# Mixture-of-experts rows kept dense in expert order through the feed-forward stage and scattered by token at its end

## What was changed

Five things change together.

- The gate is computed for each chunk in the attention stage (`top_logit`, `exps`, `row_gate`) and multiplies the row x as it is copied out of PSUM (`rows_out`); the gate is positive, so it passes through relu and both products.
- Each expert tile is stored at the first row that its expert has not filled yet, in order, so that the next tile overwrites the padding; the stores wait for one another. A 385th column carries the token's number. y_rows thus holds 3072 dense rows in expert order.
- The feed-forward stage takes those rows in their order with plain loads. Nothing drains between the stages: the first four tiles of rows are loaded during the last expert tiles, two are transposed before the last tile's second product and two in its middle.
- `ff_out` has the roles of its operands exchanged: g is the stationary operand and w_out moves. A step has 12 matmuls of 384 columns where it had 9 of 512.
- The result leaves row by row: ACT and DVE copy four banks, and POOL scatters each to the token numbers with an indirect DMA. Before, one DMA for each block stored the transposed result.

```diff
             def rows_out(n, use, slot, fresh):
-                act.wait_ge(s.x_posed_a, n + 1)
+                act.wait_ge(s.gate_done, n + 1)
                 if not fresh:
                     act.wait_ge(s.x_out[slot], 16 * use)
-                act.activation(xt[slot][...], ps_x[:, :, 0:2 * DH], ACT.Copy).then_inc(s.xt_done, 1)
+                act.activation(xt[slot][...], ps_x[:, :, 0:2 * DH], ACT.Copy, scale=gate[slot][:, :]).then_inc(s.xt_done, 1)
+            def exps(n, slot, fresh):
+                act.wait_ge(s.max_done, n + 1)
...
+                act.activation(l_exp[slot][:, 0:E], lgt[...n...], ACT.Exp, bias=l_max[slot][:, :]).then_inc(s.exps_done, 1)
+            def top_logit(n, slot, fresh):
+                dve.wait_ge(s.log_done, n + 1)
...
+                dve.tensor_reduce(l_max[slot][:, :], lgt[...n...], AX.X, ALU.max, negate=True).then_inc(s.max_done, 1)
+            def row_gate(n, slot, fresh):
+                dve.wait_ge(s.exps_done, n + 1)
...
+                dve.tensor_reduce(l_sum[slot][:, :], l_exp[slot][:, :], AX.X, ALU.add).then_inc(s.sum_done, 1)
+                dve.wait_ge(s.sum_done, n + 1)
...
+                dve.reciprocal(gate[slot][:, :], l_sum[slot][:, :]).then_inc(s.gate_done, 1)
                     next_state(b, c)
                     if not (fresh and c == 0):
                         logits(n - 1)
+                        top_logit(n - 1, (c + 1) % 2, fresh and c < 3)
                     own_term(n, (NC // 2) * b + c // 2, c % 2)
+                    if not (fresh and c == 0):
+                        row_gate(n - 1, (c + 1) % 2, fresh and c < 3)
                     x_columns(n, c % 2, fresh and c < 2)
...
-            def a_out(i, slot):
+            def a_out(i, slot, stored):
+                row = act.value_load(tile_start[0:1, bass.ds(i, 1)], min_val=0, max_val=N)
                 act.wait_ge(s.ye_done, i + 1)
-                act.dma_start(y_rows[bass.ds(i * P, P), :], ye[slot][:, :]).then_inc(s.ye_out[slot], 16)
+                act.wait_ge(s.ye_out[1 - slot], 16 * stored)
+                act.dma_start(y_rows[bass.ds(row, P), :], ye[slot][:, :]).then_inc(s.ye_out[slot], 16)
...
+            i = SLOT_TILES - 1
+            up(i, 0, False)
+            down(i - 1, 1, False)
+            h_pose(i, 0, False)
+            rows_T(0, 0, 0, True)
+            rows_T(1, 1, 0, True)
+            down(i, 0, False, rows_between=True)
-            pe.wait_ge(s.ye_done, SLOT_TILES)
-            pe.wait_ge(s.xlo_done, NI)
-            pe.wait_ge(s.ye_out[0], 16 * ((SLOT_TILES + 1) // 2))
-            pe.wait_ge(s.ye_out[1], 16 * (SLOT_TILES // 2))
-            pe.drain().then_inc(s.moe_pe_end, 1)
...
-                for k in range(KD):
-                    cols = slice(P * k, P * k + P)
-                    out = bank[5 + k][:, :]
-                    pe.matmul(out, wout_hi[:, f, cols], ghi[f % GS][:, :], start=(f == 0), stop=False)
-                    pe.matmul(out, wout_hi[:, f, cols], glo[f % GS][:, :], start=False, stop=False)
-                    last = pe.matmul(out, wout_lo[:, f, cols], ghi[f % GS][:, :], start=False, stop=(f == KF2 - 1))
+                for u in range(SUB):
...
+                    rows = slice(P * u, P * u + P)
+                    to = bank[OUT_BANKS[u]][:, 0:D]
+                    pe.matmul(to, ghi[f % GS][:, rows], wout_hi[:, f, :], start=(f == 0), stop=False)
+                    pe.matmul(to, ghi[f % GS][:, rows], wout_lo[:, f, :], start=False, stop=False)
+                    last = pe.matmul(to, glo[f % GS][:, rows], wout_hi[:, f, :], start=False, stop=(f == KF2 - 1))
...
+            def scatter(b, par, u):
...
+                pool.indirect_dma_start(out, bass.IndirectOffsetOnAxis(ap=out_ids[:, par, u:u + 1], axis=0), ob[u][:, :], None).then_inc(s.out_in[u], 16)
```

More of the change, by code:

```diff
@@ L50 @@
 GS = 4
-Y_STEPS = (2, 4, 6, 8)
+Y_STEPS = (4, 6, 8, 10)
+DY = D + 1
+OUT_BANKS = (0, 3, 4, 5)
 PART = KD * F1
@@ L138, in build @@
         aged = at("aged", [P, G, 2, DH], F32)
+        l_max = two(at, "l_max", [P, 1])
+        l_exp = two(at, "l_exp", [P, E + 1])
+        l_sum = two(at, "l_sum", [P, 1])
+        gate = two(at, "gate", [P, 1])
         att_end = at_end()
@@ L207, in build @@
         wout_raw = ff("wout_raw", [P, KF2, D], F32)
[L208 to L215, removed]
+        yf = [ff(f"yf{i}", [P, DY], F32) for i in range(SUB)]
+        x2hi = [ff("x2hi0", [P, KD, BT], F32R)]
+        x2lo = [ff("x2lo0", [P, KD, BT], F32R)]
+        assert ff_end() <= big_end() + 4 * D * NI
+        gs, gs_end = arena(nc, big_end() + 4 * D * NI)
+        he = two(gs, "he", [P, BT])
+        gf = two(gs, "gf", [P, BT])
+        ghi = [gs(f"ghi{i}", [P, BT], F32R) for i in range(GS)]
+        glo = [gs(f"glo{i}", [P, BT], F32R) for i in range(GS)]
+        ob = [gs(f"ob{i}", [P, D], F32) for i in range(SUB)]
+        assert gs_end() <= x_h_end
         last_raw, last_raw_end = arena(nc, raws_at)
         win_raw = last_raw("win_raw", [P, KD, F2], F32)
-        assert ff_end() <= raws_at and last_raw_end() == raws_end()
+        assert last_raw_end() == raws_end()
+        later_x, later_x_end = arena(nc, raws_at)
+        x2hi.append(later_x("x2hi1", [P, KD, BT], F32R))
+        x2lo.append(later_x("x2lo1", [P, KD, BT], F32R))
+        assert later_x_end() <= raws_end()
         bank = [ctx.enter_context(nc.psum_tensor(f"bank{i}", [P, 512], F32)) for i in range(8)]
@@ L314, in build @@
             ye_out = [sem("ye_out0"), sem("ye_out1")]
-            yg_in = [sem(f"yg_in{i}") for i in range(SUB)]
+            yf_in = [sem(f"yf_in{i}") for i in range(SUB)]
+            out_in = [sem(f"out_in{i}") for i in range(SUB)]
             x_out = [sem("x_out0"), sem("x_out1")]
@@ L408, in _, with load_y @@
             sp.dma_start(wout_raw[:, :, :], w_out.rearrange("(k p) d -> p k d", p=P)).then_inc(s.wout_in, 16)
[L411 to L414, removed]
+            def load_y(b, u):
+                sp.wait_ge(s.y_posed, SUB * b - SUB + u + 1)
+                sp.wait_ge(s.out_id_done, SUB * b - SUB + u + 1)
+                sp.dma_start(yf[u][:, :], y_rows[bass.ds((SUB * b + u) * P, P), :]).then_inc(s.yf_in[u], 16)
+            for slot in range(2):
+                sp.wait_ge(s.ye_out[slot], 16 * ((SLOT_TILES + 1 - slot) // 2))
+            with sp.Fori(1, NB) as b:
+                for u in range(SUB):
+                    load_y(b, u)
+            for u in range(SUB):
+                sp.wait_ge(s.out_in[u], 16 * NB)
         @block.gpsimd
@@ L518, in expert_split @@
                 for part in range(2):
-                    pool.wait_ge((s.x_posed, s.down_done)[part], done + 1)
+                    pool.wait_ge((s.up_done, s.down_done)[part], done + 1)
                     pool.sem_inc(s.pool_turn, 1)
@@ L524, in expert_split @@
                           s.split_lo, PIECES)
-            for i in range(NI):
+            for i in range(SLOT_TILES):
                 gather(i)
@@ L541, in _, with block_lows @@
                 split(win_hi[:, :, cols], win_lo[:, :, cols], win_raw[:, :, cols], 2 * PIECES * 2 + 2 * (E - 2) + q + 1, s.win_done, 1)
[L544 to L560, removed]
+            def block_lows(b, par, first, second):
                 for f in range(KF2):
@@ L567, in block_lows @@
                     pool.tensor_tensor(glo[f % GS][:, :], gf[f % 2][:, :], ghi[f % GS][:, :].bitcast(F32), ALU.subtract).then_inc(s.g_lo, 1)
[L568 to L576, removed]
+                    if not first and 2 <= f < 2 + SUB:
+                        scatter(b - 1, 1 - par, f - 2)
+            def scatter(b, par, u):
+                if u % 2:
+                    pool.wait_ge(s.ob_v, SUB // 2 * b + u // 2 + 1)
+                else:
+                    pool.wait_ge(s.ob_a, SUB // 2 * b + u // 2 + 1)
+                pool.sem_inc(s.pool_turn, 1)
+                pool.wait_ge(s.out_id_done, SUB * b + u + 1)
+                pool.sem_inc(s.pool_turn, 1)
+                pool.indirect_dma_start(out, bass.IndirectOffsetOnAxis(ap=out_ids[:, par, u:u + 1], axis=0), ob[u][:, :], None).then_inc(s.out_in[u], 16)
+            block_lows(0, 0, True, False)
+            with pool.Fori(0, (NB - 2) // 2) as j:
+                block_lows(2 * j + 1, 1, False, False)
+                block_lows(2 * j + 2, 0, False, False)
+            block_lows(NB - 1, 1, False, False)
+            for u in range(SUB):
+                scatter(NB - 1, 1, u)
         @block.vector
@@ L827, in _, with out_id, x2_low @@
                     v_hT(i, slot, False)
[L828 to L839, removed]
+            def out_id(b, par, u, fresh):
+                dve.wait_ge(s.yf_in[u], 16 * b + 16)
+                if not fresh:
+                    dve.wait_ge(s.out_in[u], 16 * b - 16)
+                    dve.sem_inc(s.dve_turn, 1)
+                dve.tensor_copy(out_ids[:, par, u:u + 1], yf[u][:, D:DY]).then_inc(s.out_id_done, 1)
+            def x2_low(b, par, u, fresh):
+                m = SUB * b + u
```

(113 more changed lines are left out.)

156 lines of the change are left out of this document (92 added, 64 removed).

## What the kernel has to compute

```
y = recurrent attention(r, k, v, w, u)          # per head: out = r (state + u k v), state = w state + k v
x = y as (3072 tokens, 384 channels)
logits = x @ w_gate; e = argmax(logits)          # 8 experts, one for each token
gate = 1 / (sum(exp(logits - max)) + 1e-9)
out[t] = gate[t] * (relu(x[t] @ w1[e]) @ w2[e])  # w1 384x1024, w2 1024x384
h = out @ w_in; g = h if h > 0 else exp(h) - 1   # w_in 384x2048
result = g @ w_out                               # w_out 2048x384
```

## The kernel as it stood

| | before |
|---|---|
| time, median of 3 | 927.49 us (926.98 to 928.53) |
| profiled execution, its own time | 930.06 us |
| its span | 928.3 us |
| PE busy | 858.8 us (93%) |
| DVE busy | 381.8 us (41%) |
| ACT busy | 248.8 us (27%) |
| POOL busy | 415.1 us (45%) |

### Profiler output for the unedited kernel

How to read it: one execution, slowest core, us unless ns; L and a number is a source line. 1 busy time by engine, 2 the same in 40 slices (tenths; PEclk the granted TensorE clock), 3 DMA queues, 4 the chain that set the end, 5 groups by cost and what they waited for, 6 DMA issues and landing times.

```text
span 928.3 us, 15850 instructions
## 1 busy us (share of the span) xinstructions
PE 858.8 (93%) x5027; PEld 744.4 (80%) x5027; DVE 381.8 (41%) x735; ACT 248.8 (27%) x504; POOL 415.1 (45%) x314
## 2 busy tenths in 40 slices
PE   4998997547999999999996899999999999999997
PEld 4998996337999999999996588888888888888885
DVE  7888896602333333333332445333233223233221
ACT  2333331001222122222211334322323323323322
POOL 8655662473676364471700243343343342443332
PEclk9999999577999999999999799999999999999999
DMA  5987994452424232407000100000100100100000
GB/s 164 256 246 231 262 261 151 146 154 52 143 97 162 85 110 79 153 18 291 24 18 31 30 25 9 35 26 9 43 18 10 42 26 0 42 25 0 35 0 35
DMA packets 46276, 82.34 MB, mean 89 GB/s; under 512 B 6416, under 2 KB 21648, under 8 KB 45840
## 3 DMA queue, kind: packets, MB, share of 16 engines
q1 hardware_dynamic: 37632, 64.51, 21.8%
q0 software_dynamic: 3584, 11.01, 4.4%
q10 hardware_dynamic: 5008, 6.11, 1.8%
HBM read 66.08 MB, written 15.53 MB: 88 GB/s over the span
## 4 chain that ended last, share of the span: by engine, by line
PE 72%; issue 14%; SPq 5%; POOL 3%; DVE 3%; DMA 1%; ACT 1%; POOLq 0%; ACTq 0%; DVEq 0%; PEldq 0%
PE bank L1152 10%; PE bank L1154 10%; PE bank L1153 10%; PE bank L1228 5%; PE bank L1230 5%; PE bank L1229 5%; PE bank L1242 5%; PE bank L1244 5%; PE bank L1243 5%; PE bank L1177 3%; POOL glo L567 2%; PE bank L1053 2%; PE bank L1093 1%; PE bank L1083 1%; PE bank L1076 1%
## 5 line engine op out<-in xcount | busy, mean ns | idle before, releaser
L567 POOL TENSOR_TENSOR glo<-gf,ghi 128x512 fp32r<-128x512 f32 x96 | 124.1, 1293 | 242.3 <-ACT ghi L997 242.2
L1012 ACT ACTIVATE he<-bank 128x512 f32<-128x512 f32 x96 | 57.4, 598 | 265.3 <-PE bank L1230 265.3
L1228 PE MATMUL bank<-x2hi,win_hi 128*128 128x512 f32 x288 | 115.1, 400 | 1.8 <-DVE x2lo L842 1.8
L1242 PE MATMUL bank<-ghi,wout_hi 128*128 128x512 f32 x288 | 112.3, 390 | 1.2 <-POOL glo L567 1.2
L1230 PE MATMUL bank<-x2hi,win_lo 128*128 128x512 f32 x288 | 113.3, 393 | 0.0
L1229 PE MATMUL bank<-x2lo,win_hi 128*128 128x512 f32 x288 | 113.2, 393 | 0.0
L1244 PE MATMUL bank<-ghi,wout_lo 128*128 128x512 f32 x288 | 112.2, 390 | 0.0
L1243 PE MATMUL bank<-glo,wout_hi 128*128 128x512 f32 x288 | 112.1, 389 | 0.0
L853 DVE TENSOR_SCALAR he<-he 128x512 f32<-128x512 f32 x96 | 40.9, 426 | 162.1 <-ACT he L1012 162.1
L1152 PE MATMUL bank<-w_sb,hThi 128*128 x248 | 88.1, 355 | 15.4 <-issue 13.6
L1153 PE MATMUL bank<-w_sb,hThi 128*128 x248 | 85.4, 344 | 1.6 <-issue 1.6
(11 more groups left out here) (173 smaller groups left out, 1486.0 us busy)
## 6 DMA issues: line engine op xcount, KB each, us to landing
w_raw_up<-w SPq DMA_DIRECT2D x12, 768.0 KB, 5.5
w_raw_down<-w SPq DMA_DIRECT2D x12, 768.0 KB, 6.6
w_raw<-w SPq DMA_DIRECT2D x24, 256.0 KB, 4.6
y_rows<-ye ACTq DMA_DIRECT2D x31, 192.0 KB, 2.4
k_in<-kT SPq DMA_DIRECT2D x48, 96.0 KB, 3.2
r_in<-rT SPq DMA_DIRECT2D x48, 96.0 KB, 3.4
kn_in<-kn SPq DMA_DIRECT2D x24, 192.0 KB, 3.7
vT_in<-vT SPq DMA_DIRECT2D x48, 96.0 KB, 3.2
```

What stands on the lines that cost most here:

```text
L567: pool.tensor_tensor(glo[f % GS][:, :], gf[f % 2][:, :], ghi[f % GS][:, :].bitcast(F32), ALU.subtract).then_inc(s.g_lo, 1)
L1012: act.activation(he[f % 2][:, :], bank[3 + f % 2][:, :], ACT.Exp).then_inc(s.exp_done, 1)
L1228: pe.matmul(bank[3 + f % 2][:, :], win_hi[:, k, cols], x2hi[par][:, k, :], start=(k == 0), stop=False)
L1242: pe.matmul(out, wout_hi[:, f, cols], ghi[f % GS][:, :], start=(f == 0), stop=False)
```

## Timing with the edit

New time over old: 0.9952, so close to no change.

| | before | after |
|---|---|---|
| time, median of 5 | 927.65 us (926.98 to 928.91) | 922.87 us (922.53 to 924.05) |
| profiled execution, its own time | 930.06 us | 923.88 us |
| its span | 928.3 us | 921.2 us |

The ratio of the times is 0.9952, with a 95% interval of 0.9940 to 0.9963: faster by 4.8 us, where 11.5 us had been forecast. The profiled execution of the kernel before lies 2.4 us above its median and the one after 1.0 us, so the difference of the spans, 7.1 us, is larger than that of the times.

The account below looks back on a forecast made before the run. TensorE was taken to bound all stages touched: 927.5 - 16 (change of stages) + 4 (`ff_out`) + 1 (end) - 1 (routing) + 0.5 (gate) = 916 us, between 909 and 924 us 8 times in 10.

Parts of the forecast that it names:

- this gain at about 16 us: Change of stages: of 23.3 us between last expert matmul and first `ff_out`, about 16 us are saved.
- the three `ff_in` steps that remain and one split: Change of stages: 27 needed matmuls, 6.1 us, plus about 1 us for the first high and low split.
- the cost of the feed-forward steps: `ff_out`: 12 matmuls take 2.09 us where 9 took 2.04, 0.05 us more in 96 steps, about 4 us.
- a fixed part for each of more matmuls: `ff_out`: the columns stay the same; the extra 0.05 us a step pays a fixed part for each matmul.
- four scatters in place of one transfer: End of the kernel: four scatters issued one by one make it about 1 us longer.
- 0.5 us for the gate: Attention stage: three small VectorE operations and a ScalarE round trip, partly hidden, cost 0.5 us in all.
- The rival that VectorE would make TensorE wait: Attention stage: VectorE, 80% busy, delays TensorE 0.8 us in 24 chunks, 19 us, giving 935 us; slower had chance 0.05.
- The routing: Between its tables and the first tile: the softmax steps go, about 1 us less.

## Looking back

### Why the forecast had the direction and not the size

The forecast was 916 us, 11.5 us less than before; measured were 922.87 us, 4.8 us less.

**Main cause.** The kernel is 4.8 us faster because TensorE no longer stands still between the expert stage and the feed-forward stage. From the last `down` matmul to the first `ff_out` the traces show 23.3 us before and 7.2 us after, 16.2 us less. With the rows again loaded and transposed only after the last expert tile, and all else as changed, the kernel took 936.06 us, 13.2 us more than the changed kernel and 0.92% more than the kernel before. The prediction had put this gain at about 16 us, from the three `ff_in` steps that remain and one split, and that step held. Part of it is the clock: after the pause of the kernel before, the granted clock is 0.50 of full speed from 517 to 520 us, and the first 12 matmuls of 512 columns stand 0.43 us apart (the first two 0.56) instead of 0.23 us. By the Trainium skill, "TensorE: Matmul & The Clock Gate", section "What's actually happening", an idle TensorE falls back to 1.2 GHz and needs sustained work to return to 2.4; the traces agree: the kernel before and the changed one with the rows loaded late are at 0.50 behind their pause and at 1.00 from 524.0 and 517.2 us on, and the changed kernel, without one, stays at a granted clock of 1.00 and at 0.23 us.

**What failed first: the cost of the feed-forward steps.** The prediction took two spacings from the kernel before, 0.1745 us for a matmul of 384 columns and 0.227 us for one of 512, and added 0.05 us in each of 96 steps, which is 4.8 us and was entered as 4. It held `ff_in` for untouched. Measured from the first `ff_out` to the last matmul, the stage takes 7.7 us more: summed over the trace, 4.8 us in `ff_out` (0.05 us a step, as forecast) and 2.8 us in `ff_in` (0.03 us a step). That the first part came out as forecast doesn't confirm its reason, a fixed part for each of more matmuls: with `ff_out` back at 9 matmuls of 512 columns, only 2.4 of the 7.7 us went.

| kernel | half steps, `ff_in` and `ff_out` | stretch |
|---|---|---|
| before | 2.04, 2.04 | 394.6 us |
| changed | 2.07 to 2.10, 2.09 to 2.11 | 402.3 us |
| changed, old shape of `ff_out` | 2.06 to 2.10, 2.07 to 2.09 | 399.9 us |
| changed, old offsets of the operands | 2.08, 2.11 | 402.9 us |
| changed, `ff_in` in its old banks | 2.07 to 2.10, 2.09 to 2.11 | 402.3 us |
| changed, old shape, offsets and banks together | 2.04, 2.04 | 393.7 us |

In the kernel before, the 9 matmuls of a half step without transposes in or before it stand 226 or 227 ns apart, with few exceptions (224 to 236). In the changed kernel the same matmuls of `ff_in` stand between 225 and 238 ns apart, in patterns that repeat from step to step, 0.2316 us on average; in `ff_out` the first seven distances are 0.176 us on average and the later ones 0.173. So it isn't one slower spacing but an uneven one, `ff_in` included. The even spacing came back only when the old shape, the old offsets and the old banks came back together. Over the changed kernel that is 8.6 us, of which the old shape alone had brought 2.4. Expert order and plain loads in the kernel before left its steps at 4.08 us, and a drain ahead of the stage left the changed kernel's at 4.18, so neither the order of the rows nor the missing drain is it. Whether the offsets or the banks of `ff_in`, of the outputs and of the transposes complete the shape was not separated, and why they act on each other is open. Nor does it need another engine at work: with the old offsets, six matmuls of an `ff_in` from 703.23 to 704.38 us stood 0.230 us apart while DVE, ACT, POOL and the DMA engines were idle. The Trainium skill says in "TensorE: Matmul & The Clock Gate", section "Step-by-step: what each phase is for", that weight loads and the streamed operand have SBUF read ports of their own, so that a weight load takes no read bandwidth from the running matmul. These runs don't refute that, but they show that shape and placement of the operands can change the spacing together by 2% (0.2267 to 0.2316 us).

**What failed second: the end.** The prediction allowed 1 us for four scatters in place of one transfer; the traces show 3.8 us. The scatters are issued one by one on GpSimd, 1.28 us apart, at 911.57, 912.86, 914.14 and 915.42, and the span ends 5.8 us after the last of them has started. Of these 5.8 us, 0.97 are the instruction itself and 4.6 are GpSimd's closing DRAIN, until 920.96; in the kernel before, such a DRAIN ended at 924.1, behind the last store, and cost nothing. With the last block stored by plain DMAs from SyncE, each as its bank was copied (the placement by token left out for these rows), the end took 3.4 us in place of 9.9, and the kernel 917.81 us in place of 922.87. The first gathers of the kernel before had shown a spacing of 1.25 to 1.28 us, but the prediction priced neither three of them in series nor what follows the last. The Trainium skill, "DMA: Bandwidth & Descriptors", section "Anatomy of one DMA — SWDGE (gpsimd) path", puts most of such a transfer's fixed 2 us down to the confirmation of its last write. The landing took 2.6 us here, how much of it is the confirmation no run shows, and it is not what the end waits for: the last scatter had landed at 918.0, 3 us before the DRAIN ended.

**Smaller terms.** In the attention stage the prediction counted 0.5 us for the gate; the last chunk's logits came 1.8 us later, at 155.8 us where it was 154.0. One trace of each can't tell the two apart: the nine traces with the new attention stage have 154.3 to 157.1 us, the two with the old one 154.0 and 155.1. The rival that VectorE would make TensorE wait 0.8 us in each chunk, 19 us in all, did not happen. The routing gave back 1.1 us, as forecast (1 us). The expert stage took 3.1 us less in the profiled execution, which had not been forecast; in the kernels with the changed expert stage it took 322.3 to 325.4 us, in the two with the old one 326.6 and 326.8, and the cause was not isolated. Outside the span, the profiled execution had 1.8 us before and 2.7 after.

In sum the prediction missed 3.7 us in the feed-forward stage and 2.8 at the end; the attention stage added 1.3 in these two traces, which is within their spread, and the shorter expert stage offset part of it.

### What to carry to other kernels

A pause of the bounding engine between two stages is priced well from the timeline: the distance between the last instruction of the one stage and the first of the other, less the work that must stand there, the low clock after it included. When operands of a long matmul stream change shape or place, the spacing of the matmuls left untouched is to be measured again too; 0.03 us a step over 93 steps was 2.8 us here. At the end of a program, transfers issued one by one count in full, and so does the closing DRAIN of the engine that issued the last one; the last block wants the path with the shortest end even where the others use another.

### What the runs showed of the hardware

- The same fp32 matmul of 512 columns ran at an even spacing of 226 to 227 ns or at uneven ones of 224 to 241 ns, 0.231 us on average, at the full granted clock and without idle time of TensorE. Shape, offset in SBUF and PSUM bank decided together which: 4.08, 4.16, 4.18 or 4.19 us for a step with the same columns.
- Moving only x2 by 1920 and 192 bytes turned an `ff_in` that took 2.10 and 2.07 us in alternate blocks into one of 2.08 us in all, while `ff_out` rose from 2.09 to 2.11 us to 2.11 in all.
- GpSimd's closing DRAIN ended 4.6 us after the end of its last instruction in all eight kernels in which that was a scatter, and 4.3 to 4.7 us after it in the three in which it was a subtraction. It costs time only where GpSimd is the last to finish.
- An indirect DMA of 128 rows of 1536 bytes took 1.28 us from one issue to the next on GpSimd, and the span ended 5.8 us after the last had started; four plain DMAs of the same rows left 3.4 us from the last matmul to the end.
